# Batch 0's queries and keys: two tokens to a partition, turned by matmuls of 64 columns

## What was changed

The queries and keys of tiles 0 to 3 of batch 0 are loaded in four transfers of two tiles each instead of eight of one. Within such a pair of tiles, partition p gets tokens 2p and 2p+1, so a contiguous piece is 512 B (two tokens of one head) instead of 256 B. To bring back the token order, each parity of tokens is turned on its own: for each head one matmul takes the 64 columns of that head and parity as the stationary operand and the identity as the moving one, instead of one transpose for two heads. The copy out of PSUM writes every second column of both tiles of the pair, so the scores of either tile wait for both turns of keys and queries. Tile 4 is loaded and turned as before. The orders of the three engines and the PSUM banks of the prologue are changed to go with it, and keys are loaded ahead of queries.

```diff
--- before.py
+++ after.py
@@ -118,12 +118,12 @@
         return [job for job in side if job[0] == "SC"] + [job for job in side if job[0] != "SC"]
 
 
-    PRO_PE = jobs(0, "TK.0 TQ.0 SC.0 TQ.1 TK.1 SC.1 TK.2 TQ.2 SC.2 PT.0 TQ.3 PV.0 TK.3 PT.1 SC.3 TQ.4 TK.4 PT.2 SC.4 "
-                     "PV.1 PV.2 MP.0 PT.3 MP.1 PV.3 PT.4 MP.2 PV.4 MP.3 M.0 M.1 XT.0 XT.1 UA.0 UA.1 XT.2 XT.3 UA.2 UA.3")
+    PRO_PE = jobs(0, "TK.0 TQ.0 TK.1 TQ.1 SC.0 SC.1 TK.2 TQ.2 TK.3 TQ.3 PT.0 SC.2 PT.1 PV.0 SC.3 TQ.4 TK.4 PT.2 PV.1 SC.4 "
+                     "MP.0 PT.3 PV.2 MP.1 PV.3 PT.4 MP.2 PV.4 MP.3 M.0 M.1 XT.0 XT.1 UA.0 UA.1 XT.2 XT.3 UA.2 UA.3")
     PRO = [job for job in PRO_PE if job[0] not in ("MP", "XT")]
-    PRO_ACT = jobs(0, "TK.0 TQ.0 TQ.1 TK.1 TK.2 EX.0 TQ.2 EX.1 PT.0 TQ.3 PV.0 EX.2 TK.3 PT.1 TW.0 TQ.4 TK.4 PT.2 TW.1 "
-                      "EX.3 PV.1 PV.2 EX.4 PT.3 PT.4 PV.3 TW.2 PV.4 CW.0 M.0 M.1 CW.1 UA.0 UA.1 CW.2 UA.2 UA.3 CW.3")
-    PRO_DVE = jobs(0, "SH.0 SH.1 NO.0 NO.1 SH.2 PV.0 NO.2 SH.3 SH.4 NO.3 PV.1 PV.2 NO.4 PV.3 PV.4 "
+    PRO_ACT = jobs(0, "TK.0 TQ.0 TK.1 TQ.1 EX.0 TK.2 TQ.2 EX.1 TK.3 TQ.3 PT.0 PT.1 EX.2 PV.0 TW.0 TQ.4 TK.4 EX.3 PT.2 PV.1 TW.1 "
+                      "EX.4 PT.3 PV.2 PV.3 PT.4 TW.2 PV.4 CW.0 M.0 M.1 CW.1 UA.0 UA.1 CW.2 UA.2 UA.3 CW.3")
+    PRO_DVE = jobs(0, "SH.0 SH.1 NO.0 NO.1 SH.2 PV.0 NO.2 SH.3 PV.1 NO.3 SH.4 PV.2 NO.4 PV.3 PV.4 "
                       "M.0 M.1 UA.0 UA.1 UA.2 UA.3")
     CW_GROUP = 2
     NCW = KF // CW_GROUP
@@ -138,10 +138,10 @@
 
 
     BANKS = {("M", 0, 0): (2,), ("M", 0, 1): (3,)}
-    for kind, firsts in (("TQ", (6, 7, 1, 0, 5)), ("TK", (7, 0, 5, 5, 4)), ("PT", (6, 4, 1, 4, 4)), ("UA", (6, 0, 7, 5))):
+    for kind, firsts in (("TQ", (6, 1, 1, 5, 0)), ("TK", (7, 0, 0, 4, 1)), ("PT", (6, 7, 4, 5, 6)), ("UA", (6, 0, 7, 5))):
         for t, n in enumerate(firsts):
             BANKS[kind, 0, t] = (n,)
-    for kind, firsts in (("SC", (4, 6, 4, 6, 4)), ("PV", (6, 0, 6, 0, 4))):
+    for kind, firsts in (("SC", (4, 6, 0, 6, 6)), ("PV", (4, 0, 4, 0, 4))):
         for t, n in enumerate(firsts):
             BANKS[kind, 0, t] = (n, n + 1)
     for job in SEQ[len(PRO):]:
@@ -219,9 +219,7 @@
         ZONE_A = 69632
         zone_a = zone(ZONE_A)
         qn, at = place("qn", [P, 3, PAIRS * P], F32, zone_a)
-        q_t, _ = place("q_t", [P, PAIRS, P], F32, at - PAIRS * P * 4)
         kn, at = place("kn", [P, 3, PAIRS * P], F32, at)
-        k_t, _ = place("k_t", [P, PAIRS, P], F32, at - PAIRS * P * 4)
         vn, at = place("vn", [P, 2, PAIRS, 2, D], F32, at)
         prob, at = place("prob", [P, 2, C], F32, at)
         p_t, at = place("p_t", [P, PAIRS, P], F32, at)
@@ -289,8 +287,8 @@
         for x in ("q", "k"):
             nat[x], at = place(f"{x}_pro", [P, NT, H * D], F32, at)
         v_pro, at = place("v_pro", [P, NT, PAIRS, 2, D], F32, at)
-        q_t_odd, at = place("q_t_odd", [P, PAIRS, P], F32, at)
-        k_t_odd, at = place("k_t_odd", [P, PAIRS, P], F32, at)
+        q_t, at = place("q_t", [P, 2, PAIRS, P], F32, at)
+        k_t, at = place("k_t", [P, 2, PAIRS, P], F32, at)
         p_t_odd, at = place("p_t_odd", [P, PAIRS, P], F32, at)
         assert at <= zone_b + ZONE_B
 
@@ -459,15 +457,19 @@
         def odd(b, t):
             return b == 0 and t % 2 == 1
 
+        def nat_pair(x, t):
+
+            return nat[x][:, t:t + 2, :].rearrange("p t x -> p (t x)").rearrange("p (h i d) -> p h i d", h=H, i=2)
+
         def q_tile(b, t):
             if b > 0:
                 return blocks(qn, b, t).rearrange("p (g s) -> p g s", g=PAIRS)
-            return q_t_odd if odd(b, t) else q_t
+            return q_t[:, t % 2, :, :]
 
         def k_tile(b, t):
             if b > 0:
                 return blocks(kn, b, t).rearrange("p (g s) -> p g s", g=PAIRS)
-            return k_t_odd if odd(b, t) else k_t
+            return k_t[:, t % 2, :, :]
 
         def parity(b, t):
             return tile_no(b, t) % 2
@@ -614,7 +616,15 @@
                     src, loaded = {"q": (q_in, q_first), "k": (k_in, k_first)}[x]
                     load_natural(nat[x][:, int(t), :], src, 0, int(t), loaded)
 
-            load_first("q.0 k.0 q.1 k.1 q.2 k.2 q.3 k.3")
+            def load_two(text):
+                for x, t in (job.split(".") for job in text.split()):
+                    src, loaded = {"q": (q_in, q_first), "k": (k_in, k_first)}[x]
+                    t = int(t)
+                    sp.dma_start(nat_pair(x, t).rearrange("p h i d -> p h (i d)"),
+                                 src[0, :, t * P:(t + 2) * P, :].rearrange("h (p i) d -> p h (i d)", i=2)
+                                 ).then_inc(loaded[t], DMA)
+
+            load_two("k.0 q.0 k.2 q.2")
             sp.dma_start(t1l_raw[:, :, :],
                          w_tok1[0:KS * P, :].rearrange("(t p) n -> p t n", p=P)).then_inc(t1_loaded, DMA)
             for r in range(2):
@@ -857,10 +867,14 @@
                 n = rows(t) if kind in ("TQ", "TK", "PT", "PV") else P
                 bank = banks[BANKS[job][0]]
                 grouped = bank.rearrange("p (g s) -> p g s", g=PAIRS)
-                if kind == "TQ":
-                    nc.scalar.copy(q_tile(b, t)[:, :, 0:n], grouped[:, :, 0:n]).then_inc(q_t_ready, 1)
-                elif kind == "TK":
-                    nc.scalar.copy(k_tile(b, t)[:, :, 0:n], grouped[:, :, 0:n]).then_inc(k_t_ready, 1)
+                if kind in ("TQ", "TK"):
+                    dst, ready = (q_t, q_t_ready) if kind == "TQ" else (k_t, k_t_ready)
+                    if t < KS:
+
+                        dst = dst.rearrange("p a g (s i) -> p g a s i", i=2)[:, :, :, :, t % 2]
+                        nc.scalar.copy(dst, bank.rearrange("p (g a s) -> p g a s", g=PAIRS, a=2)).then_inc(ready, 1)
+                    else:
+                        nc.scalar.copy(dst[:, t % 2, :, 0:n], grouped[:, :, 0:n]).then_inc(ready, 1)
                 elif kind == "PT":
                     nc.scalar.copy(p_tile(b, t)[:, :, 0:n], grouped[:, :, 0:n]).then_inc(p_t_ready, 1)
                 elif kind == "PV":
@@ -1427,14 +1441,20 @@
                 bank = banks[BANKS[job][0]]
                 n = rows(t) if kind in ("TQ", "TK", "SC", "PT", "PV") else P
                 if kind in ("TQ", "TK"):
-                    pe.wait_ge((q_first if kind == "TQ" else k_first)[t], DMA)
-                    src = nat["q" if kind == "TQ" else "k"][0:n, t, :]
+                    first, x = (q_first, "q") if kind == "TQ" else (k_first, "k")
+                    pe.wait_ge(first[t // 2 * 2], DMA)
                     for g in range(PAIRS):
-                        last = nc.tensor.transpose(bank[:, g * P:g * P + n], src[:, g * P:(g + 1) * P],
-                                                   ident[0:n, 0:n])
+                        for e in range(2) if t < KS else ():
+                            last = nc.tensor.matmul(bank[e * D:(e + 1) * D, g * P:(g + 1) * P],
+                                                    nat_pair(x, t // 2 * 2)[:, 2 * g + e, t % 2, :], ident[:, :],
+                                                    start=True, stop=True)
+                        if t == KS:
+                            last = nc.tensor.transpose(bank[:, g * P:g * P + n], nat[x][0:n, t, g * P:(g + 1) * P],
+                                                       ident[0:n, 0:n])
                 elif kind == "SC":
-                    pe.wait_ge(q_t_ready, tile_no(b, t) + 1)
-                    pe.wait_ge(k_t_ready, tile_no(b, t) + 1)
+                    turned = min(t // 2 * 2 + 2, NT) if b == 0 else tile_no(b, t) + 1
+                    pe.wait_ge(q_t_ready, turned)
+                    pe.wait_ge(k_t_ready, turned)
                     two, qt, kt = both(job)[:, :, region(job)], q_tile(b, t), k_tile(b, t)
 
                     for g in range(PAIRS):
```

## What the kernel has to compute

```python
# attention over chunks of 64 tokens, per head
scores = scale * np.matmul(q_c, k_c.transpose(0, 1, 2, 4, 3))
attn = softmax(scores)                       # last axis, 64 keys
out = np.matmul(attn, v_c)                   # q, k, v: (8, 8, 576, 64) f32
x = out.transpose(0, 2, 1, 3).reshape(8, 576, 512)
# token mixing, then channel mixing
h = np.maximum(x.transpose(0, 2, 1) @ w_tok1, 0.0) @ w_tok2      # d_tok 256
u = x + h.transpose(0, 2, 1)
x2 = u + np.maximum(u @ w_ch1, 0.0) @ w_ch2                      # d_ch 1536
# gated unit: h = relu(x2 @ w_in), second half normalised, mixed over tokens
# by w_spatial plus b_spatial, times the first half, then @ w_out
```

## Baseline

| | |
|---|---|
| median of 3 runs | 1214.3 us |
| profiled execution | 1213.9 us |
| its span | 1212.1 us |
| TensorE busy | 1188.5 us (98%) |
| VectorE busy | 601.7 us (50%) |
| ScalarE busy | 317.1 us (26%) |
| first maximum of the prologue starts | 9.25 us |
| first channel block on the chain of waits | 45.91 us |

### Profiler output for the unedited kernel

One profiled execution on the slowest core, in us unless ns is written; L12 is line 12 of the kernel. 1 busy time (PEld: TensorE's weight loads), 2 busy tenths in 40 slices (PEclk: granted clock), 3 DMA queues, 4 the chain that ended last, 5 costly groups with the idle time before them and its releaser, 6 DMA issues.

```text
span 1212.1 us, 20301 instructions
## 1 busy us (share of the span) xinstructions
PE 1188.5 (98%) x7898; PEld 1016.0 (84%) x7898; DVE 601.7 (50%) x1272; ACT 317.1 (26%) x615; POOL 300.2 (25%) x415
## 2 busy tenths in 40 slices
PE   5999999999999999999999999999999999999998
PEld 5877878788888888888888888889989988998997
DVE  5354453763764754746643251165634643562552
ACT  5442111121221221221221121134323332442422
POOL 4572143451542451632603051040000000000000
PEclk9999999999999999999999999999999999999999
DMA  9563153563464452642601811201110210201001
GB/s 234 121 126 70 47 118 73 125 144 71 104 143 94 119 119 70 157 96 74 158 14 44 192 41 35 78 36 52 62 44 1 79 70 9 79 36 44 1 10 69
DMA packets 260767, 98.79 MB, mean 82 GB/s; under 512 B 227968, under 2 KB 238208, under 8 KB 260672
## 3 DMA queue, kind: packets, MB, share of 16 engines
q1 hardware_dynamic: 195104, 66.49, 22.4%
q0 software_dynamic: 12192, 24.99, 7.4%
q10 hardware_dynamic: 53376, 6.02, 3.5%
HBM read 64.36 MB, written 33.03 MB: 80 GB/s over the span
## 4 chain that ended last, share of the span: by engine, by line
PE 95%; DVE 2%; SPq 1%; DMA 1%; issue 0%; ACT 0%; ACTq 0%; DVEq 0%
PE acc L1511 24%; PE hid L1496 24%; PE acc L1359 16%; PE hid L1359 9%; PE side L1359 9%; PE side L1408 3%; PE side L1368 3%; PE side L1460 2%; PE side L1444 1%; SPq L594 1%; DMA k_pro<-in_k 1%; PE side L1401 1%; PE side L1387 0%; DMA qn<-in_q 0%; PE hid L1368 0%
## 5 line engine op out<-in xcount | busy, mean ns | idle before, releaser
L1118 DVE SCALAR_TENSOR_TENSOR hidl<-hid,hidh 128x512 fp32r<-128x512 f32 x108 | 74.3, 688 | 201.7 <-ACT hidh L895 201.4
L1511 PE MATMUL acc<-hidh,w2h 128*128 128x512 f32 x432 | 170.7, 395 | 1.6 <-DVE hidl L1118 1.6
L1511 PE MATMUL acc<-hidh,w2l 128*128 128x512 f32 x432 | 168.4, 390 | 0.0
L1511 PE MATMUL acc<-hidl,w2h 128*128 128x512 f32 x432 | 168.3, 390 | 0.0
L895 ACT ACTIVATE hidh<-hid 128x512 fp32r<-128x512 f32 x108 | 64.6, 598 | 368.3 <-PE hid L1496 365.7
L1511 PEld LDWEIGHTS acc<-hidh,w2h 128*128 128x128 f32 x432 | 81.0, 188 | 19.7 <-DVE hidl L1118 2.3
L1496 PE MATMUL hid<-uh_a,w1h 128*128 128x512 f32 x240 | 94.9, 396 | 0.6 <-DVE ul_a L1115 0.6
L1511 PEld LDWEIGHTS acc<-hidh,w2l 128*128 128x128 f32 x432 | 81.1, 188 | 17.0
L1511 PEld LDWEIGHTS acc<-hidl,w2h 128*128 128x128 f32 x432 | 81.2, 188 | 16.2
L1496 PE MATMUL hid<-uh_a,w1l 128*128 128x512 f32 x240 | 93.6, 390 | 0.0
L1496 PE MATMUL hid<-ul_a,w1h 128*128 128x512 f32 x240 | 93.5, 390 | 0.0
(11 more groups left out here) (317 smaller groups left out, 2681.6 us busy)
## 6 DMA issues: line engine op xcount, KB each, us to landing
x2l_raw<-x_scratch SPq DMA_DIRECT2D x32, 256.0 KB, 4.9
out<-out_tile SPq DMA_DIRECT2D x32, 256.0 KB, 2.0
vn<-in_v POOLq DMA_DIRECT2D x126, 64.0 KB, 2.6
kn<-in_k SPq DMA_DIRECT2D x448, 16.0 KB, 2.1
p_scratch<-prob POOLq DMA_DIRECT2D x24, 256.0 KB, 2.8
prob<-p_scratch POOLq DMA_DIRECT2D x96, 64.0 KB, 2.6
u_scratch<-x_nat SPq DMA_DIRECT2D x24, 256.0 KB, 2.0
qn<-in_q ACTq DMA_DIRECT2D x324, 16.0 KB, 2.2
```

The costliest lines, as they stand in the source:

```text
L1118: return nc.vector.scalar_tensor_tensor(lo, src, 0.0, hi.bitcast(F32), op0=ALU.max, op1=ALU.subtract)
L1511: last = nc.tensor.matmul(acc[:, c, :], w, x, start=(f == 0 and e == 0), stop=(f == KF - 1 and e == len(ops) - 1))
```

## On the chip

The kernel now needs 0.82% more time.

The kernel after takes 1224.93 us (median of 6 runs, 1223.08 to 1230.15) against 1215.3 us before (6 runs, 1213.01 to 1217.58). The ratio is 1.0082, with a 95% interval of 1.0069 to 1.0095: 0.8% slower, about 9.6 us, and outside the predicted range of 1210.8 to 1217.2 us.

What follows compares the result with a forecast made beforehand. VectorE's softmax chain ahead of the first channel block was taken as near-critical; 3.6 us lost at the start against 3 to 4 us gained sums to about zero (-3 to +3 us): 1213.8 us, range 1210.8 to 1217.2.

Steps and rivals of the forecast that it cites:

- the start of the blocks is what can move: Ahead of the first channel block: the change acts only in the first 46 us; the blocks begin at 45.91 us.
- VectorE's chain from its first maximum to its last product: Prologue softmax, called near-critical: 22.6 us before the change, about 18 of them work; last product ends at 31.85 us.
- the first maximum at 12.9 us: VectorE's start in the prologue: moves from 9.25 to about 12.9 us, needing 1 MB landed and four turns.
- a turn by 64-column matmuls: TensorE in the prologue: eight fp32 matmuls cost about 1.7 and 0.85 us if the two halves overlap.
- the slower side that the prediction named: Prologue turns: half-array matmuls do not overlap, turns cost twice, first maximum slips beyond 16 us; about 1219 us; slower 0.10.
- coming 3 us sooner: Prologue loads: half the descriptors of 2 MB removed, loads end some 3 us sooner, the 2.03 us wait before tile 4 goes.
- about 1.2 us of waiting: VectorE's waiting behind its first maximum, beside 18.1 us of work; last product ends near 32.2 us against 31.85.
- 3 to 4 us from earlier data: VectorE's prologue chain: the gain from earlier loads, eaten by 3.6 us lost at the start.
- The statement that the amount of work behind it is unchanged: Behind VectorE's softmax chain: PT, token matmuls and transposes are unchanged in amount.
- this loss at the start: VectorE's first maximum comes later: 3.6 us lost, offset by 3 to 4 us from earlier data.
- only the moment at which that stretch begins can move: From 45.91 us on TensorE runs the channel blocks back to back, and nothing there is touched.

## Review

### Why the prediction was wrong

**Main cause.** The new order and banks of the jobs ahead of the first channel block make VectorE wait. The kernel before with the new order and banks alone took 1226.0 us against 1215.0, as slow as the whole change (1224.9 us), and its first block began at 55.0 us instead of 45.9. The other way round, in two kernels in which a stall of VectorE in the first block (told below) was kept away, putting the old order back under the new loads and turns moved the first block from 55.8 to 50.0 us (kernel times 1225.0 and 1219.2, ratios 1.0069 and 1.0043). The largest single piece is the place of the values of tile 2 (PV.2), behind six token matmuls and the turn of tile 3's probabilities on TensorE, in a bank shared with that turn, while VectorE takes them before it normalises tile 4. Putting them forward, with that stall again kept away, brought the first block from 55.8 to 51.9 us and the time from 1225.0 to 1220.8 us; without keeping it away, the first block came forward by 3.2 us and the median stayed at 1224.6 us.

**What was right.** The prediction said that the start of the blocks is what can move, and that VectorE's chain from its first maximum to its last product sets it: both moved by the same 8.5 us. It put the first maximum at 12.9 us; it came at 12.24 us (12.0 to 13.7 over the runs with the new turns). It gave a turn by 64-column matmuls 1.7 us early and 0.85 us later; the first two took 1.97 and 1.80 us for eight, the later ones 1.04 to 1.09. That is 1.6 to 1.8 times the four transposes (1.11 and 0.60 us), and not twice the estimate, so the slower side that the prediction named is not what happened; whether the two halves of the array overlap, the trace does not show. The loads did move faster, 321 GB/s instead of 235 between 3 and 6 us. Tile 4's load left the chain of waits, but not by coming 3 us sooner: it landed at 23.1 us instead of 23.55.

**The step that failed.** "With 18.1 us of work and about 1.2 us of waiting behind it, its last product ends near 32.2 us." The work was right. The 1.2 us of waiting, for which the prediction gives no working, was 10.2 us: 2.17 us ahead of the scores of tile 2, 1.17 and 1.66 us ahead of the values of tiles 0 and 1, 3.30 us ahead of those of tile 2, and 1.9 us of a sum held up by GpSimd. The last product ended at 40.35 us. The term has two faults. First, the kernel before already waited 4.8 us there, and the new data path does not remove it: with the old order put back under the new loads and turns, the waits were 5.1 us. The prediction counted on 3 to 4 us from earlier data. Second, about 5 us more came with the new order: the values of tile 2 stand behind the token matmuls of tile 0 (MP.0), MP.0 behind GpSimd's subtraction of the remaining token weights, and PV.2 also behind the copy of tile 3's turned probabilities (PT.3) from the bank that they share. The kernel before had PV.1 and PV.2 side by side ahead of MP.0, and VectorE took both without a wait. The prediction set no job of TensorE against this part of VectorE's chain.

**The statement that the amount of work behind it is unchanged** was true and did not help: the amounts are the same, the places are not.

**What the data path costs.** With the order put back, pair loads and 64-column turns kept, and the collision told next kept away, the kernel took 1219.2 us against 1214.3 (ratio 1.0043, 1.0027 to 1.0058). Its first maximum came 3.1 us later than before (12.32 against 9.25 us), because the first scores need two tiles loaded and four turns, and the first block 4.0 us later. The prediction had this loss at the start right, but expected the earlier data to pay for it. It did not: VectorE's waits behind its first maximum were for TensorE and ScalarE, and the one load still on the chain, the queries of tiles 2 and 3, held TensorE for 0.8 to 1.5 us.

**The collision in the first block.** It was not forecast. A load of batch 1 held VectorE for 1.3 us in one trace and 1.8 us in another, and two operations of 0.17 and 0.69 us then took 1.8 to 2.6 us each under GpSimd's subtractions; TensorE waited 4.3 us and then ran at half clock, for about 7 us in the kernel after and 3 us with the old order. So the prediction's "only the moment at which that stretch begins can move" does not hold either: the rest of the span, 1166.2 us before and 1166.8 to 1167.7 us in five kernels without the collision, was 1173.9 us in the two traces that have it. (Two more kernels without it, the new order alone and the one with extra matmuls told below, took 1169.4 and 1172.1 us; why was not tried.) With the data path alone, moving VectorE's turn of batch 1's tile 1 behind that normalisation took the time from 1224.6 to 1219.2 us. In the kernel after it moved the median by nothing (1224.9 and 1225.0 us); there it explains the slowest execution, 1230.15 us.

**The half clock** was 13 us long in the kernel after (3 us before, at 25 to 28 us). It is not the main cause: with TensorE given extra matmuls in its gap, the clock was back by 31 us, MP.0 took 1.6 instead of 2.9 us, and the first block still started at 55.2 us. Its own share is not settled, since the extra matmuls held up the turn of tile 2's probabilities by about 1.1 us; the wait ahead of the values of tile 2 fell from 3.30 to 2.60 us.

**Open.** In the kernels with the new turns TensorE stood still for 1.0 to 2.7 us in the middle of the scores of tile 2, with no semaphore that the profile shows; in the kernel after this was 1.5 of the 2.17 us ahead of these scores. The run with the new order and the old turns had no such stop; there the same wait was 3.38 us, behind a load. The cause of the stop was not tried.

### What to carry to other kernels

A new order must be walked through on every engine that the chain touches: for each job of the near-critical engine, what stands ahead of its producer, and whose copy its bank waits for. "The same amount of work" says nothing about it. "The data comes earlier" says nothing either while the chain waits for engines. When a change has two parts, such as a data path and an order, run each alone first: here either alone cost about as much as both, the data path half of it by a collision behind the first block. And before an early stage is shifted by some microseconds, look at which short VectorE operations sit in the gaps of a chain of GpSimd operations: here a wait of 1.3 us grew to 4.3 us on TensorE.

### What the runs showed of the hardware

- VectorE operations from SBUF to SBUF waited for a running GpSimd subtraction: sums of 0.17 us took 1.77 to 2.32 us and ended with it, a product with two SBUF inputs took 2.55 instead of 0.69 us and ended 0.55 us after it. A reduction, a reciprocal and operations that read PSUM kept their lengths beside it (0.64 to 0.70, 0.20 and 0.69 us). A product that had begun 0.03 us ahead of the subtraction kept its 0.69 us, and the subtraction took 2.92 us instead of 2.38. The Trainium skill, page "SBUF — State Buffer", section "Who interferes with whom", says that VectorE and GpSimd share one pair of ports as an exclusive lock for a whole instruction, and that a scalar operation in a two-port mode and a tensor-tensor operation with both inputs in SBUF contend while a reduction does not. The traces agree.
- With batch 0's queries and keys in half as many pieces the queues moved 320 to 324 GB/s between 3 and 6 us, against 235 and 240 in the two kernels with the old loads. From 6 to 9 us the gain was small: 206 to 235 GB/s against 199 and 212.
- Four transposes of 128 columns took 1.11 us at 9 us and 0.60 us at 13 us, and the third turn of 64-column matmuls 1.04 us in one execution and 1.92 us in another, all under a recorded granted clock of 1.00. So the recorded clock does not show this slow start. Together with the landing of the first loads it moves the first maximum by up to 1.7 us from run to run (11.99 to 13.68 us).
